# Moving the second of two safety checks, and most of the gate work, from the opening into the dense layer

### What is the reference?

```python
f = 1.0 / (1.0 + np.exp(-f_logit))
for t in range(S):                      # attention
    state = f[:, :, t, :, None] * state + np.einsum('bhd,bhe->bhde', k[:, :, t], v[:, :, t])
    y[:, :, t] = np.einsum('bhd,bhde->bhe', q[:, :, t], state)
...
h = x @ w_in                            # dense layer
sp = np.where(h > 20.0, h, np.log1p(np.exp(np.minimum(h, 20.0))))
g = h * np.tanh(sp)
x = g @ w_out
...
logits = x @ w_gate                     # routed layer: best expert, its probability
h = np.maximum(np.einsum('ecd,edf->ecf', disp, w1), 0.0)
y = np.einsum('ecf,efd->ecd', h, w2)
```

### What does the change do?

The first flag covers six chunks and needs three gates; the second covers chunks 6 to 11 and is made within the first dense group, whose later groups then stand behind the second branch. The gates of chunks 6 to 11 are made one chunk at a time, in steps 3 to 8 of that group. Chunk 0 goes up to its scores, and chunk 1 through its sums, ahead of the first flag; as their growth factors are then computed before the flag is known, their sums are capped at 40. All bounds move from GpSimd to DVE. The product of the output weights with the gate moves from the dense layer to the opening. The loads have another order, and the constants are loaded from ScalarE's queue.

```diff
-GATES = [(0, 1), (1, 3), (3, 6), (6, 9), (9, 12)]
-FIRST = 2
+GATES = [(0, 1), (1, 3), (3, 6)] + [(T, T + 1) for T in range(6, NT)]
+FIRST, KNOWN = 3, 6
+EARLY = (0, KNOWN)
...
 def prologue_schedule():
-    return [("gate", 0), ("gate", 1), ("pre", 0), ("total", 0), ("flag", 0), ("mix", 0)]
+    return [("gate", 0), ("gate", 1), ("pre", 0), ("grow", 0), ("mix", 0), ("early_scores", 0), ("gate", 2),
+            ("total", 0), ("flag", 0), ("pre", 1)]
...
 def first_schedule():
-    out = [("grow", 0)]
+    out = []
     for T in range(TG):
-        out.append(("scores", T))
+        out.append(("scores", T) if T else ("masks", 0))
+        if 0 < T < TG - 1:
+            out.append(("pre", T + 1))
         if T + 1 < TG:
-            out += [("pre", T + 1), ("grow", T + 1), ("mix", T + 1)]
-        out += [("gate", FIRST + T), ("state", T, 0), ("y", T), ("x", T)]
-        if T:
-            out.append(("w_in", T - 1))
-    return out + [("total", 1), ("flag", 1), ("pre", TG), ("mix", TG), ("state", TG, 0)]
+            out += [("grow", T + 1), ("mix", T + 1)]
+        if T == 1:
+            out.append(("gate_product",))
+        out += [("state", T, 0), ("y", T), ("x", T)]
+        if T == 0:
+            out.append(("w_in", 0))
+        if T == 1:
+            out.append(("gate_weights",))
+    return out + [("pre", TG), ("grow", TG), ("mix", TG), ("state", TG, 0)]
...
 def body_schedule():
...
-        if n == 1:
-            out.append(("gate_weights",))
         if n >= LAG:
             out.append(("down", n - LAG))
-        if g == 0 and i % 2 == 0 and i // 2 + 2 < SPLITS:
-            out.append(("w_in", i // 2 + 2))
-        elif g == 0 and i % 2:
-            out.append(("w_out", i // 2))
+        if g == 0:
+            if i % 2 == 0 and i // 2 + 1 < SPLITS:
+                out.append(("w_in", i // 2 + 1))
+            elif i % 2:
+                out.append(("w_out", i // 2))
+            if 3 <= i < 3 + len(GATES) - FIRST:
+                out.append(("gate", FIRST + i - 3))
+            if i in (7, 11):
+                out.append(("total", 1 + (i - 7) // 4))
+            elif i == 13:
+                out.append(("flag", 1))
...
             load_f(0)
-            sp.dma_start(cst[:], consts[:, 0:CONST_FIRST]).then_inc(s_cst, 16)
             load_f(1)
             load_qkv(0)
+            load_f(2)
+            load_qkv(1)
+            load_w_in(0)
+            sp.dma_start(w_gate_s[:], w_gate.rearrange("(c p) n -> p c n", p=P)).then_inc(s_wg, 16)
+            sp.dma_start(w_turned[:], w_out_t.rearrange("(c p) f -> p c f", p=P)).then_inc(s_wt, 16)
             for k in range(FIRST, len(GATES)):
                 load_f(k)
-            load_qkv(1)
-            load_w_in(0)
+            load_w_in(1)
             load_qkv(2)
-            sp.dma_start(w_gate_s[:], w_gate.rearrange("(c p) n -> p c n", p=P)).then_inc(s_wg, 16)
-            sp.dma_start(w_turned[:], w_out_t.rearrange("(c p) f -> p c f", p=P)).then_inc(s_wt, 16)
-            load_w_in(1)
+            load_w_out(0)
             load_qkv(3)
-            load_w_out(0)
             load_w_in(2)
...
             def gate(k):
-                if k == 0:
-                    for i in range(FIRST):
-                        bound(i)
+                if k == 0 or k >= FIRST:
+                    bound(k)
+                if k == 1:
+                    bound(2)
                 a, b = GATES[k]
                 dve.wait_ge(s_fn, k + 1)
...
+            def cap(T):
+
+                up_to, _ = pre_bank(T)
+                dve.wait_ge(s_pc, T + 1)
+                vec.tensor_scalar(kd[:, T % 2].rearrange("p a t -> p (a t)"), up_to, SAFE, None, ALU.min).then_inc(s_cap, 1)
...
+            act.dma_start(cst[:], consts[:, 0:CONST_FIRST]).then_inc(s_cst, 16)
...
-                run(OPENING, False)
+                run(OPENING + BODY, False)
                 act.wait_ge(s_flag, 2)
                 unsafe = act.value_load(flag[0:1, 1:2], min_val=0, max_val=1)
                 with act.If(unsafe == 0):
-                    run(BODY + TAIL, False)
+                    run(LATER + TAIL, False)
```

More of the change, by code:

```diff
@@ L105, in prologue_schedule @@
 def prologue_schedule():
-    return [("gate", 0), ("gate", 1), ("pre", 0), ("total", 0), ("flag", 0), ("mix", 0)]
+    return [("gate", 0), ("gate", 1), ("pre", 0), ("grow", 0), ("mix", 0), ("early_scores", 0), ("gate", 2),
+            ("total", 0), ("flag", 0), ("pre", 1)]
 def first_schedule():
-    out = [("grow", 0)]
+    out = []
     for T in range(TG):
-        out.append(("scores", T))
+        out.append(("scores", T) if T else ("masks", 0))
+        if 0 < T < TG - 1:
+            out.append(("pre", T + 1))
         if T + 1 < TG:
-            out += [("pre", T + 1), ("grow", T + 1), ("mix", T + 1)]
-        out += [("gate", FIRST + T), ("state", T, 0), ("y", T), ("x", T)]
-        if T:
-            out.append(("w_in", T - 1))
-    return out + [("total", 1), ("flag", 1), ("pre", TG), ("mix", TG), ("state", TG, 0)]
+            out += [("grow", T + 1), ("mix", T + 1)]
[7 more added lines that the diff above has]
+    return out + [("pre", TG), ("grow", TG), ("mix", TG), ("state", TG, 0)]
 def body_schedule():
-    out = [("grow", TG)]
+    parts = [[], []]
     states = TG + 1
@@ L129, in body_schedule @@
         g, i = divmod(n, NF1)
+        out = parts[g > 0]
         if g < NG - 1 and 1 <= i <= 4 * TG:
@@ L166, in body_schedule @@
     assert not routing
-    return out
+    return parts
 def tail_schedule():
@@ L209, in build @@
         lg = sb("lg", [P, TG, E])
-        tmx = sb("tmx", [P, 2])
+        tmx = sb("tmx", [P, 3])
         tm1 = sb("tm1", [1, 2])
@@ L306, in y_bank, with flag_row @@
             return A0 if T >= TG else b2
+        def flag_row(i):
+            return (b2, b5)[i][0:1, DM:DM + P]
         acc_bank = [b0, b1, b2]
@@ L325, in build @@
         s_zero, s_init = sem("out_zeroed"), sem("slots_cleared")
-        s_fbp = sem("later_logit_bounded")
         s_fb, s_fe, s_fn, s_nl = sem("logit_bounded"), sem("gate_exp"), sem("gate_log"), sem("neg_log_gate")
@@ L330, in build @@
         s_L, s_Ls = sem("prefix_sum"), sem("suffix_sum")
+        s_cap = sem("sums_capped")
         s_P, s_PN, s_PS = sem("prefix_decay"), sem("prefix_growth"), sem("suffix_decay")
@@ L358, in build @@
         block = ctx.enter_context(nc.Block())
-        PROLOGUE, OPENING, BODY, TAIL = prologue_schedule(), first_schedule(), body_schedule(), tail_schedule()
+        PROLOGUE, OPENING, (BODY, LATER), TAIL = (prologue_schedule(), first_schedule(), body_schedule(),
+                                                  tail_schedule())
         GV = 2 + 8 * LEVELS - 2
@@ L483, in _ @@
             nc.gpsimd.memset(far[:, DM + 1:ROW], FAR).then_inc(s_far, 1)
[L484 to L492, removed]
+            for item in BODY + LATER + TAIL:
+                if item[0] == "up" and item[1] < NG * NF1:
                     n = item[1]
@@ L522, in gate @@
                 x = fb[:, k % 2, 0:(b - a) * DM]
[L523 to L526, removed]
+                act.wait_ge(s_fb, k + 1)
                 nc.scalar.activation(x, x, ACT.Exp, scale=-1.0).then_inc(s_fe, 1)
@@ L548, in grow @@
                 up_to, _ = pre_bank(T)
-                nc.scalar.activation(kd[:, T % 2].rearrange("p a t -> p (a t)"), up_to, ACT.Exp).then_inc(s_PN, 1)
+                own = kd[:, T % 2].rearrange("p a t -> p (a t)")
+                if T in EARLY:
+                    act.wait_ge(s_cap, EARLY.index(T) + 1)
+                nc.scalar.activation(own, own if T in EARLY else up_to, ACT.Exp).then_inc(s_PN, 1)
             def general(T, base):
@@ L654, in run @@
                         mix(item[1])
-                    elif item[0] == "scores" and unsafe:
+                    elif item[0] in ("scores", "masks") and unsafe:
                         general(item[1], base)
@@ L677, in run @@
                             nc.scalar.copy(lg[:], acc[:, :, DM:WO]).then_inc(s_lg, 1)
-                    elif item[0] == "gate_weights":
+                    elif item[0] == "gate_product":
                         act.wait_ge(s_wog, 1)
                         nc.scalar.copy(wog[:], b0).then_inc(s_wogs, 1)
+                    elif item[0] == "gate_weights":
                         act.wait_ge(s_wogt, 1)
@@ L698, in _ @@
                 with act.If(unsafe == 0):
-                    run(BODY + TAIL, False)
+                    run(LATER + TAIL, False)
                 with act.Else():
-                    run(BODY + TAIL, True, TG)
+                    run(LATER + TAIL, True, KNOWN)
             with act.Else():
-                run(OPENING + BODY + TAIL, True)
+                run(OPENING + BODY + LATER + TAIL, True)
             act.wait_ge(s_wide, 2)
@@ L720, in bound @@
                 dve.wait_ge(s_f[k], 16)
+                if k >= 2:
+                    dve.wait_ge(s_nl, k - 1)
```

(58 more changed lines are left out.)

### What does the profiler show before the change?

The page is one execution under the profiler, slowest core; times in us unless marked ns, Lnnn a source line. Parts: engine busy times, 40 slices in busy tenths (PEclk is TensorE's granted clock), DMA queues, the critical chain, the costliest instruction groups (busy, mean ns, idle before and its releaser), DMA issues.

```text
span 489.9 us, 8937 instructions
## 1 busy us (share of the span) xinstructions
PE 435.0 (89%) x3440; PEld 405.5 (83%) x3440; DVE 335.5 (68%) x656; ACT 244.3 (50%) x484; POOL 135.6 (28%) x112
## 2 busy tenths in 40 slices
PE   2576789999999999999999999905999999999993
PEld 1354478999989899889999999805999999999993
DVE  1587459797888666786656888652877867867831
ACT  3182347666655546554556667520644553563420
POOL 0520103324323523214433375140022022022112
PEclk9998979999999999999999999965999999999998
DMA  8489966730031230110070010019276667667100
GB/s 294 176 287 388 385 191 216 246 115 19 0 93 58 85 92 1 41 52 19 34 258 0 3 48 1 0 54 340 91 255 217 227 224 240 216 197 274 59 32 28
DMA packets 31477, 68.00 MB, mean 139 GB/s; under 512 B 2612, under 2 KB 22092, under 8 KB 31040
## 3 DMA queue, kind: packets, MB, share of 16 engines
q1 hardware_dynamic: 29120, 62.57, 37.3%
q0 software_dynamic: 2304, 4.74, 2.6%
HBM read 55.47 MB, written 14.19 MB: 142 GB/s over the span
## 4 chain that ended last, share of the span: by engine, by line
PE 76%; DMA 12%; DVE 4%; issue 3%; SPq 2%; ACT 1%; POOL 0%; POOLq 0%; ACTq 0%; DVEq 0%
PE acc L1260 20%; PE bank L1243 19%; DMA xs<-dispatched 7%; PE bank L1305 7%; PE acc L1305 7%; PE bank L1292 4%; PE bankA L1292 4%; PE bankA L1220 3%; DMA qkk<-in_qk 3%; PE bankA L1158 3%; SPq L424 2%; PE bankA L1243 2%; PE bankA L1140 1%; PE acc L1272 1%; DMA nl<-in_f_logit 1%
## 5 line engine op out<-in xcount | busy, mean ns | idle before, releaser
L495 POOL TENSOR_SCALAR mu<-mu 128x384 f32<-128x384 f32 x64 | 79.7, 1246 | 184.8 <-ACT mu L593 184.7
L859 DVE TENSOR_TENSOR g_raw<-mh,ml 128x384 f32<-128x384 f32 x64 | 36.0, 562 | 50.2 <-ACT ml L601 49.8
L1260 PE MATMUL acc<-w_out_hi,g_hi 128*128 128x392 f32 x192 | 65.8, 342 | 0.7 <-DVE g_lo L872 0.5
L1243 PE MATMUL bank<-xT_hi,w_in_hi 128*128 128x384 f32 x177 | 65.2, 368 | 0.5 <-issue 0.4
L949 DVE TENSOR_TENSOR w_lo<-stage,w_hi 128x768 fp32r<-128x768 f32 x64 | 59.7, 954 | 8.6 <-ACT w_hi L610 8.6
L1260 PE MATMUL acc<-w_out_hi,g_lo 128*128 128x392 f32 x192 | 65.3, 340 | 0.0
L1260 PE MATMUL acc<-w_out_lo,g_hi 128*128 128x392 f32 x192 | 65.3, 340 | 0.0
L514 POOL DMA_INDIRECT out<-xa,tok x24 | 28.5, 1188 | 128.6 <-DVE xa L980 112.4
L1243 PE MATMUL bank<-xT_lo,w_in_hi 128*128 128x384 f32 x177 | 60.1, 339 | 0.0
L1243 PE MATMUL bank<-xT_hi,w_in_lo 128*128 128x384 f32 x177 | 60.0, 339 | 0.0
L603 ACT ACTIVATE g_hi<-g_raw 128x384 fp32r<-128x384 f32 x64 | 33.6, 525 | 47.5 <-DVE g_raw L859 47.5
(11 more groups left out here) (164 smaller groups left out, 1045.9 us busy)
## 6 DMA issues: line engine op xcount, KB each, us to landing
stage<-in_moe_w SPq DMA_DIRECT2D x16, 1536.0 KB, 7.7
qkk<-in_qk SPq DMA_DIRECT2D x12, 704.0 KB, 4.6
dispatched<-far SPq DMA_DIRECT2D x4, 1158.0 KB, 11.3
xs<-dispatched SPq DMA_DIRECT2D x8, 579.0 KB, 7.7
vt<-in_v SPq DMA_DIRECT2D x12, 384.0 KB, 4.1
w_in_raw<-in_moe_w_in SPq DMA_DIRECT2D x4, 768.0 KB, 12.9
w_turned<-in_moe_w_out_turned SPq DMA_DIRECT2D x1, 3072.0 KB, 12.8
w_out_raw<-in_moe_w_out SPq DMA_DIRECT2D x2, 1536.0 KB, 15.0
```

The source lines that it names most:

```text
L495: nc.gpsimd.tensor_scalar(mu[:, n % 2], mu[:, n % 2], E20, None, ALU.min).then_inc(s_um, 1)
L859: vec.tensor_tensor(g_raw[:, (n - 1) % GR], mh[:, (n - 1) % 2], ml[:, (n - 1) % 2], ALU.mult).then_inc(s_g, 1)
L1243: last = mm(mlp_bank(n)[:, 0:GN], w[a][:, c, f * P:(f + 1) * P], xT[g % 2][b][:, c], start=(c == 0 and a == b), stop=(c == KC - 1 and a == 1))
L1260: last = mm(acc_bank[j][:, 0:WO], gT[a][:, n % GR, j * P:(j + 1) * P], w[b][:, f], start=(f == 0 and a == b), stop=(f == NF1 - 1 and a == 1))
```

### What were the times without the change?

| | |
|---|---|
| time, median of 3 runs | 490.87 us (490.02 to 491.44) |
| profiled execution: its time, its span | 491.68 us, 489.9 us |
| busy: PE, DVE, ACT, POOL | 435.0, 335.5, 244.3, 135.6 us |
| DMA bytes, mean rate | 68.00 MB, 139 GB/s |
| chain that ended last, by engine | PE 76%, DMA 12%, DVE 4%, issue 3% |

### What did the forecast say?

Up to the first dense group, the input DMA and then TensorE were taken to bound the kernel. 12 us gained, less 5.5 for gates and 1.5 for totals and a second branch, gave 5 us gained: 485.9 us, range 479 to 493.

### What happened to the run time?

Run time went up by 1.4%.

The changed kernel took 497.58 us (median of 4 runs, 496.83 to 497.99) against 490.85 us: ratio 1.0142, 95% interval 1.0119 to 1.0164. It is 6.7 us slower, above the forecast range. The profiled execution took 497.83 us with a span of 496.0 us, against 489.9 us before.

What follows compares the result with a forecast made beforehand.

Steps and rivals of the forecast that it cites:

- A late load, held up by SyncE's order of issue, bounds the dense layer's start: Opening: qkk load landing at 59.96 us delays the dense layer; reordered loads should land it near 51 us.
- With the loads and the opening changed, TensorE reaches the steady part 12 us earlier: Opening to dense layer: full DMA queue and gate product already done bring TensorE's steady part about 12 us forward.
- the 6 assumed: Opening: the first flag comes about 6 us later, as it needs the third gate.
- The six gates hold VectorE 11 us, of which lag and slack hide half: First dense group: six moved gates hold DVE some 1.8 us each, 11 us in all; half hidden leaves 5.5 us.
- Sums and a second branch cost 1.5 us: Totals and a second branch were forecast to add about 1.5 us to the kernel.
- The way to the slower side that the forecast named: Dense group: DVE waits out all ACT passes, nothing hidden, 8 us gained before; about 496 us; slower by over 0.3%: 0.18.

### Why was the prediction wrong?

The forecast was 485.9 us (479 to 493) and faster; measured were 497.58 us and slower. The main cause is that the gates of chunks 6 to 11 were put into the first dense group with their round trip between VectorE and ScalarE in the open: they cost 10.0 us there, more than the 9.3 us that the change had gained ahead of them. Without these gates (a constant written in their place) the kernel took 486.86 us instead of 497.58, and the six steps that hold them 29.83 us instead of 39.87. Three smaller errors, below, added to it in the same direction; with this one alone the forecast's sum would have come to about 490.4 us.

- **A late load, held up by SyncE's order of issue, bounds the dense layer's start: right.** SyncE stood at a load that waits for chunk 0's masks, and the DMA moved 114 GB/s from 20 to 30 us where it later moved 387. With the load order alone put into the kernel before it took 486.45 us against 490.37. The load bounded the first steps and not the first matmul, which was no earlier there.
- **With the loads and the opening changed, TensorE reaches the steady part 12 us earlier: right in kind, too large by 2.7 us.** At the second dense step VectorE was 12.6 us ahead (its product at 58.49 us against 71.12), but at the third, still ahead of the first late gate, 9.3 us. The first flag, at 15.54 us before, came at 22.34 us, 6.8 us later against the 6 assumed; the first dense matmul came at 45.71 us rather than 43.
- **The six gates hold VectorE 11 us, of which lag and slack hide half: this step failed.** The size of what was added was right: from the start of each bound to the next operation VectorE was held about 1.97 us, 11.8 us in all. The hiding was not: without the gates the six steps were 10.0 us shorter, though the constant kept the bound's 0.35 us of VectorE in each, so next to nothing was hidden. The six steps had no slack for it: before, TensorE, which paced them, was busy for all of their 27.03 us and VectorE for 24.25 us, so VectorE had 2.8 us free where the forecast wanted to hide 5.5. That the dense layer's lag of three steps cannot hide a delay that every step repeats is an argument; no run varied the lag. Of the 10.0 us, 5.7 are the two waits of each gate (ScalarE 1.4 us for the bound, then VectorE 1.15 us for ScalarE's two passes): with each bound made one step ahead they vanished and the kernel took 492.02 us. The other 4.3 us are the work: the combination (0.56 us), two passes of 0.53 us on ScalarE, and bounds that took 0.66 to 0.67 us instead of 0.35 us in three of six cases once they were made a step ahead. The waits alone, then, carry a little over half of the loss.
- **Sums and a second branch cost 1.5 us: too small by 2.2 us.** With the gates left out, the dense layer still lost 3.7 us (2.80 + 0.89) of its lead by the seventeenth step. Most of that lies in the step with chunk 6's cap, whose round trip to ScalarE the forecast did not count (1.42 us), and in the step with a sum's maximum (0.93 us). The second branch itself left no mark: it stands between the sixteenth and the seventeenth step, and the changed kernel's distance from the one before is 4.42 us on both sides of it.
- **Not foreseen: the expert stage, 1.7 us longer** (157.1 against 155.4 us), in the changed kernel and in all three kernels made from it (157.1 to 157.8). Putting the constants' load back on SyncE's queue did not shorten it. The cause is open.

The sum as measured at the profiled execution: -9.3 (lead at the third step) + 10.0 (gates) + 3.7 (the rest in the dense group) + 1.7 (expert stage) = +6.1 us, the difference of the spans (496.0 and 489.9 us). The forecast's sum was -5; of the 11.1 us between the two, 4.5 come from the gates, 2.7 from the lead, 2.2 from the sums and 1.7 from the expert stage. The way to the slower side that the forecast named, VectorE waiting out every one of ScalarE's passes with nothing hidden, was given as 496 us. It is what happened in the dense group; that its sum comes so near the measured time is in part luck, as it knew nothing of the expert stage's 1.7 us.

### What carries over to other kernels?

Work that is moved off a wait in the opening into a stage that is already full is not hidden. Look at how much time the engine that takes the work has left there beside the engine that paces the stage (here 2.8 us of VectorE in 27.0 us that TensorE filled), and add what goes beyond it at full price: the moved work's busy time, and every cross-engine round trip that the engine, working through its items in order, will wait out. If such work has to go there, split it by a step: issue the first half one step earlier, so that the other engine never waits for it. And test the parts of a bundle alone: here the load order by itself was 4 us faster, and the bundle that contained it 6.7 us slower.

### What did the runs show of the hardware?

VectorE ran slower beside GpSimd in two ways. In the kernel before, a VectorE product with two inputs in SBUF took 3.18 us instead of the 0.68 us of the other such products, and ended 0.3 us after the GpSimd bounds (12.26 to 18.49 us) that ran beside it, as their timelines show:

```profile
15.62 3.18 DVE L749 TENSOR_TENSOR qd<-qd,qkk 128x512 f32<-128x512 f32 x1
```

```profile
12.26 6.23 POOL L491 TENSOR_SCALAR fb<-nl 128x1152 f32<-128x1152 f32 x2 [10.80 <-DMA nl<-in_f_logit]
```

The Trainium skill's page "SBUF — State Buffer", section "SBUF: two separate sides", says that VectorE, in an operation with two SBUF inputs or in one of its two-port modes, and GpSimd share a pair of ports that is locked for a whole instruction, and that the loser blocks fully. These rows agree with it.

A VectorE bound, with one SBUF input, behaves otherwise. With the bounds one step ahead it took 0.35 us in three of its six uses and 0.66 to 0.67 us in the other three, each of which overlapped a GpSimd operation:

```profile
67.47 1.17 POOL L510 TENSOR_SCALAR mu<-mu 128x384 f32<-128x384 f32 x1 [3.04 <-ACT mu L608]
```

The bound at 67.53 us (0.67 us) ended at 68.20 us, before that operation's end at 68.64 us. So by these rows it was slowed, and not held until the other was done. No run shows whether the bound runs in a two-port mode, and the profile's spans on GpSimd are rough, so it stays open whether that section covers this case; if it does, the measurement speaks against a full lock here.

TensorE's granted clock, 1.00 from 70 to 90 us in the kernel before, averaged 0.83 there in the changed one, a mean over a window in which both levels (1.2 and 2.4 GHz) occurred: TensorE did nothing from 75 to 77 us, and the clock was 0.50 from 77 to 83 us and 1.00 from 84 to 85 us. Without the late gates it was 1.00 from 70 to 90 us again. That is a consequence of the waits here, since the chain ran through VectorE and ScalarE. Ahead of the gates the low clock did stand on the chain: after TensorE had stood still for 3.48 us until 58.79 us, the clock was 0.50 from 60 to 62 us (as it was in the kernel before from 64 to 68 us, after a wait there), and nine dense matmuls from 61.36 us took 2.54 us, where nine at 1.00 took 1.76 us (at 71.30 us in the kernel before).
